# Attention feeding a softmax-gated MLP on one core: query and key pairs 2 to 9 split once and multiplied as row tiles, with w_out, part of the first output and idle transposes moved

**Profile.** How to read it: one execution, slowest core, us unless ns; L and a number is a source line. 1 busy time by engine, 2 the same in 40 slices (tenths; PEclk the granted TensorE clock), 3 DMA queues, 4 the chain that set the end, 5 groups by cost and what they waited for, 6 DMA issues and landing times.

```text
span 439.2 us, 5988 instructions
## 1 busy us (share of the span) xinstructions
PE 420.7 (96%) x2116; PEld 314.6 (72%) x2116; DVE 289.3 (66%) x479; ACT 254.5 (58%) x291; POOL 184.2 (42%) x210
## 2 busy tenths in 40 slices
PE   4799999859999999999999999999999999999997
PEld 1233366547677769778687777876877878889997
DVE  6788899999666947656676666676676650654440
ACT  5999897745686657466464646667556612122221
POOL 2087746858763373561735608356080003220000
PEclk9999999988999999999999999999999999999999
DMA  7846531364332331231322313223210000001011
GB/s 218 210 139 215 152 112 57 104 176 137 107 116 67 105 100 43 82 102 50 96 59 82 102 40 93 75 81 103 63 40 19 18 19 36 1 0 38 18 37 54
DMA packets 25902, 36.97 MB, mean 84 GB/s; under 512 B 4368, under 2 KB 24080, under 8 KB 25872
## 3 DMA queue, kind: packets, MB, share of 16 engines
q1 hardware_dynamic: 25728, 36.59, 28.1%
q10 hardware_dynamic: 144, 0.00, 0.0%
HBM read 31.07 MB, written 5.51 MB: 83 GB/s over the span
## 4 chain that ended last, share of the span: by engine, by line
PE 83%; DVE 11%; issue 2%; ACT 2%; DMA 1%; SPq 0%; DVEq 0%; ACTq 0%
PE pv_ps L742 14%; PE out_ps L818 8%; PE h_ps L782 7%; PE out_ps L820 7%; PE out_ps L819 7%; PE h_ps L784 7%; PE h_ps L783 7%; PE s_ps L730 5%; PE s_ps L731 5%; DVE tile_sum L554 4%; PE s_ps L727 4%; PE s_ps L794 3%; DVE wout_lo L607 2%; ACT p L451 1%; PE pv_ps L820 1%
## 5 line engine op out<-in xcount | busy, mean ns | idle before, releaser
L451 ACT ACTIVATE p<-s_ps,cap_sb 112x896 f32<-112x896 f32 x96 | 96.3, 1003 | 76.8 <-PE s_ps L731 69.0
L554 DVE TRANSPOSE_TENSOR_REDUCE tile_sum<-p 128x28 f32<-128x896 f32 x96 | 105.9, 1105 | 34.1 <-ACT p L457 33.6
L457 ACT ACTIVATE p<-p,cap_sb 112x896 f32<-112x896 f32 x96 | 109.1, 1137 | 3.0
L742 PE MATMUL pv_ps<-p,v 112*64 112x448 f32 x384 | 77.5, 545 | 0.0
L818 PE MATMUL out_ps<-wout_hi,lnt_lo 128*128 128x384 f32 x168 | 58.8, 350 | 0.4 <-ACT out_rows L491 0.4
L730 PE MATMUL s_ps<-q_mix,k_lo 128*112 128x448 f32 x144 | 54.1, 376 | 5.1 <-POOL q_mix L363 4.8
L820 PE MATMUL out_ps<-wout_hi,lnt_hi 128*128 128x384 f32 x168 | 57.3, 341 | 0.0
L819 PE MATMUL out_ps<-wout_lo,lnt_hi 128*128 128x384 f32 x168 | 57.3, 341 | 0.0
L742 PEld LDWEIGHTS pv_ps<-p,v 112*64 112x64 f32 x384 | 25.4, 136 | 42.8 <-issue 42.5
L782 PE MATMUL h_ps<-win_hi,x_lo 128*128 128x512 f32 x132 | 54.8, 415 | 0.5 <-POOL x_lo L396 0.5
L731 PE MATMUL s_ps<-q_mix,k_hi 128*112 128x448 f32 x144 | 53.2, 369 | 0.0
(11 more groups left out here) (114 smaller groups left out, 660.3 us busy)
## 6 DMA issues: line engine op xcount, KB each, us to landing
q_raw<-qT SPq DMA_DIRECT2D x72, 112.0 KB, 2.6
k_raw<-kT SPq DMA_DIRECT2D x72, 112.0 KB, 2.6
v<-vP SPq DMA_DIRECT2D x48, 112.0 KB, 2.2
out<-out_rows SPq DMA_DIRECT2D x28, 192.0 KB, 1.9
solu<-w_in SPq DMA_DIRECT2D x6, 512.0 KB, 3.7
out_rows<-w_out SPq DMA_DIRECT2D x4, 384.0 KB, 3.2
wout_odd<-w_out SPq DMA_DIRECT2D x4, 384.0 KB, 3.3
x_ring<-qT SPq DMA_DIRECT2D x6, 224.0 KB, 3.2
```

The costliest lines, as they stand in the source:

```text
L451: act.activation(p[group % PROBS][0:QT, :, :], score_bank(group)[0:QT, :, 0:S], ACT.Tanh, scale=cap_sb[0:QT, 3:4]).then_inc(tanh_done, 1)
L457: act.activation(rows, rows, ACT.Exp, bias=cap_sb[0:QT, 4:5], scale=cap_sb[0:QT, 1:2]).then_inc(exp_done, 1)
L554: dve.tensor_reduce(tile_sum[:, g, :], p[group % PROBS][:, :, :].rearrange("p e (b j) -> p (e b) j", j=32), AX.X, ALU.add, apply_transpose ...
L742: last = pe.matmul(pv_ps[e * D:(e + 1) * D, 0:S], v[n % 2][:, e, g, :], probs[0:QT, e, :], start=(g == 0), stop=(g == NQ - 1))
```

**Old kernel.**

| what | value |
|---|---|
| time, median of 3 | 440.36 us |
| the profiled execution's own time | 440.98 us |
| its span | 439.2 us |
| TensorE busy | 420.7 us (96%) |
| VectorE busy | 289.3 us (66%) |
| ScalarE busy | 254.5 us (58%) |
| GpSimd busy | 184.2 us (42%) |
| tanh of one group (line 451), mean of 96 | 1003 ns |
| exp of one group (line 457), mean of 96 | 1137 ns |
| sum of one group (line 554), mean of 96 | 1105 ns |
| GpSimd: low part of k (line 357), mean of 36 | 1257 ns |
| GpSimd: low part of q, 64 rows (line 363), mean of 36 | 1185 ns |

**Reference program.**

```python
scores = cap * np.tanh(scale * np.matmul(q, k.transpose(0, 1, 3, 2)) / cap)
scores = scores - np.max(scores, axis=-1, keepdims=True)
attn = np.exp(scores)
attn = attn / (np.sum(attn, axis=-1, keepdims=True) + 1e-09)
x = np.matmul(attn, v)             # then heads side by side: 1792 x 768
h = x @ w_in
e = np.exp(h - np.max(h, axis=-1, keepdims=True))
solu = h * (e / (np.sum(e, axis=-1, keepdims=True) + 1e-09))
ln = (solu - mean(solu)) / np.sqrt(var(solu) + 1e-06) * g_ln
out = ln @ w_out
```

**Patch.** Pairs 2 to 9 are now loaded once, both heads side by side on the 128 rows, split once by GpSimd (rounded k and q, then the low parts), and multiplied as three matmuls a head on that head's 64 rows, the two heads in turn. Pairs 10 on keep the doubled form. The slots of w_out's splits move to 19, 23, 24, 27, 32, 33, 35, 36; the matmuls of rounds 1 and 2 are dealt out anew, and of tile 0's output, chunks 4 to 7 of the first half and all of the second stand in round 2. The copy of tile 0's first half waits for seven chunks of w_out instead of eight. TensorE transposes the identity eight times ahead of the first scores, and four times more in slots 1 to 4, 6 and 7; nothing reads these.

```diff
+
+EARLY = 2
+LATE = 10
...
 TAIL = len(ROUND) - 1
 IN_TILE_0 = {11: [(0, 0)], 12: [(0, 1)], 15: [(1, 0)], 16: [(1, 1)], 19: [(2, 0)], 20: [(2, 1)], 23: [(3, 0)], 24: [(3, 1)],
              26: [(4, 0)], 27: [(4, 1)], 28: [(5, 0), (5, 1)]}
-IN_0 = {1: {(0, 0): (0, 1), (2, 0): (2, 3), (3, 0): (4, 5)},
-        2: {(2, 1): (0,), (3, 0): (1, 2, 3), (4, 0): (4, 5)},
+IN_0 = {1: {(0, 0): (0,), (2, 0): (1, 2), (3, 0): (3,), (4, 0): (4, 5)},
+        2: {(2, 0): (0,), (4, 0): (1, 2, 3), (5, 0): (4, 5)},
         6: {(0, 0): (0, 1), (0, 1): (2, 3), (1, 0): (4, 5)},
         7: {(0, 0): (0, 1), (0, 1): (2, 3), (1, 0): (4, 5)}}
 TURN = {1: (3, 1), 2: (4, 1), 6: (1, 1), 7: (1, 1)}
-IN_1 = {1: {(4, 0): (0, 1), (6, 0): (2, 3), (7, 0): (4, 5)},
-        2: {(5, 0): (0, 1), (6, 0): (2, 3, 4), (7, 0): (5,)},
+IN_1 = {1: {(6, 0): (0, 1), (7, 0): (2, 3), (8, 0): (4, 5)},
+        2: {(6, 0): (0, 1, 2), (7, 0): (3, 4, 5)},
         6: {(1, 1): (0,), (2, 0): (1, 2), (2, 1): (3, 4), (3, 0): (5,)},
         7: {(2, 0): (0, 1), (2, 1): (2, 3), (3, 0): (4, 5)}}
-OUT_0 = {1: {(8, 0): (0, 1, 2), (10, 0): (3, 4, 5), (11, 0): (6, 7)},
-         2: {(7, 1): (0, 1), (8, 0): (2, 3, 4, 5), (9, 0): (6, 7)},
+OUT_0 = {1: {(10, 0): (0, 1), (11, 0): (2, 3)},
+         2: {(8, 0): (0, 1, 2, 3), (9, 0): (4, 5), (10, 0): (6, 7)},
          6: {(3, 0): (0,), (3, 1): (1, 2, 3), (4, 0): (4, 5), (4, 1): (6, 7)},
          7: {(3, 1): (0, 1), (4, 0): (2, 3, 4), (4, 1): (5, 6, 7)}}
 OUT_1 = {1: {},
-         2: {(10, 0): (0, 1, 2, 3), (11, 0): (4, 5, 6, 7)},
+         2: {(10, 1): (0, 1), (11, 0): (2, 3, 4, 5, 6, 7)},
          6: {(5, 0): (0, 1, 2, 3), (5, 1): (4, 5, 6, 7)},
          7: {(5, 0): (0, 1), (5, 1): (2, 3), (6, 0): (4, 5), (6, 1): (6, 7)}}
-OUT_TILE_0 = {(0, 0): (0, 1, 2, 3), (1, 0): (4, 5), (2, 0): (6, 7)}
+
+REST_0 = {(0, 0): (4, 5, 6), (1, 0): (7,)}
+REST_1 = {(2, 1): (0, 1, 2), (3, 0): (3, 4, 5, 6, 7)}
 
 
...
 TURN_SLOT = [ROUND[t] + TURN[form(t)][0] for t in range(1, TAIL)]
-OUT_0_SLOT = [ROUND[t] + max(OUT_0[form(t)])[0] for t in range(1, TAIL)]
-OUT_1_SLOT = [ROUND[2] + max(OUT_TILE_0)[0]] + [ROUND[t + 1] - 1 for t in range(2, TAIL)]
+OUT_0_SLOT = [ROUND[2] + max(REST_0)[0]] + [ROUND[t] + max(OUT_0[form(t)])[0] for t in range(2, TAIL)]
+OUT_1_SLOT = [ROUND[2] + max(REST_1)[0]] + [ROUND[t + 1] - 1 for t in range(2, TAIL)]
 
 WIN_SLOT = [3, 7, 11, 15, 19, 23]
-WOUT_SLOT = [21, 25, 28, 29, 31, 33, 35, 36]
-FIRST_BATCH = NQ * PLAIN + NQ
-
-
-def split_slot(n):
-
-    return {PLAIN: 9, PLAIN + 1: 17}.get(n, NQ * (n - 1))
+WOUT_SLOT = [19, 23, 24, 27, 32, 33, 35, 36]
+FIRST_BATCH = NQ * PAIRS_PER_BATCH + NQ
+
+
+def split_slots(n):
+
+    first = NQ * (n - 1) - (n < PAIRS_PER_BATCH)
+    return first, first + (1 if n < LATE else 2)
 
 
...
-        def plain(n):
-
-            return tuple(x_ring[:, 2 * (n % 3) + i, S:RING] for i in range(2))
+        def raw(n):
+
+            if n < PAIRS_PER_BATCH:
+                return tuple(x_ring[:, 2 * (n % 3) + i, S:RING] for i in range(2))
+            return tuple(a[n % 2][:, :] for a in (q_raw, k_raw))
+
+        def halves(n):
+
+            j = n % 2
+            return q_mix[j][:, 0, :], q_mix[j][:, 1, :], k_hi[j][:, 0, :], k_lo[j][:, 0, :]
 
...
-            def load_plain(n):
-                if n >= 3:
+            def load_first(n):
+                if n >= EARLY + 3:
+                    sp.wait_ge(qk_split, splits_until(n - 3, 1))
+                elif n >= 3:
                     sp.wait_ge(scores_done, NQ * (n - 2))
-                for dst, src in zip(plain(n), (qT, kT)):
+                for dst, src in zip(raw(n), (qT, kT)):
                     sp.dma_start(dst, src[2 * n:2 * n + 2].rearrange("h d s -> (h d) s")).then_inc(plain_in[n % 3], 16)
 
-            def load_qk(n, e):
-                if n > PLAIN:
-                    sp.wait_ge(qk_split, splits_until(n - 1, e))
+            def load_once(n):
+                if n >= PAIRS_PER_BATCH + 2:
+                    sp.wait_ge(qk_split, splits_until(n - 2, 1))
+                for dst, src in zip(raw(n), (qT, kT)):
+                    sp.dma_start(dst, src[2 * n:2 * n + 2].rearrange("h d s -> (h d) s")).then_inc(qk_in[n % 2], 16)
+
+            def load_twice(n, e):
+                sp.wait_ge(qk_split, splits_until(LATE - 2 + e if n == LATE else n - 1, e))
                 for half in range(2):
                     rows = slice(half * D, half * D + D)
                     sp.dma_start(q_raw[e][rows, :], qT[2 * n + e]).then_inc(qk_in[e], 16)
...
-                if g == 3 and n + 3 < PLAIN:
-                    load_plain(n + 3)
+                if slot - 1 in WIN_SLOT[:-1]:
+                    load_win(WIN_SLOT.index(slot - 1) + 1)
+                if slot - 2 in WOUT_SLOT[:-2]:
+                    load_wout(WOUT_SLOT.index(slot - 2) + 2)
+                if g == 3 and n + 3 < PAIRS_PER_BATCH:
+                    load_first(n + 3)
                 if g == 2 and n > 0 and n + 1 < PAIRS:
                     load_v(n + 1)
-                for m in range(PLAIN + 1, PAIRS):
-                    if slot == split_slot(m - 1) + 1:
-                        load_qk(m, 0)
-                    if slot == split_slot(m - 1) + 3:
-                        load_qk(m, 1)
-                if slot in WIN_SLOT[:-1]:
-                    load_win(WIN_SLOT.index(slot) + 1)
+                for m in range(PAIRS_PER_BATCH, LATE):
+                    if slot == (8 + 2 * (m - PAIRS_PER_BATCH) if m < PAIRS_PER_BATCH + 2 else split_slots(m - 2)[1] + 1):
+                        load_once(m)
+                for m in range(LATE, PAIRS):
+                    for e in range(2):
+                        if slot == NQ * (m - 2) + 2 * e + 1:
+                            load_twice(m, e)
                 if slot == 12:
                     load_wout(0)
...
 
+            def split_first(n):
+                (q, k), (q_hi, _, k_hi_, k_lo_) = raw(n), halves(n)
+                if n < PAIRS_PER_BATCH:
+                    pool.wait_ge(plain_in[n % 3], 32 * (n // 3 + (n % 3 > 0)))
+                else:
+                    pool.wait_ge(qk_in[n % 2], 32 * ((n - PAIRS_PER_BATCH) // 2 + 1))
+                if n >= EARLY + 2:
+                    pool.wait_ge(scores_done, NQ * (n - 1))
+                if n > EARLY:
+                    pool.wait_ge(qk_split, splits_until(n - 1, 1))
+                settle()
+                pool.tensor_scalar(k_hi_, k, 1.0, 1.0, ALU.mult, ALU.mult).then_inc(qk_rounded, 1)
+                pool.tensor_scalar(q_hi, q, 1.0, 1.0, ALU.mult, ALU.mult).then_inc(qk_rounded, 1)
+                pool.wait_ge(qk_rounded, 2 * (n - EARLY) + 1)
+                pool.tensor_tensor(k_lo_, k, f32(k_hi_), ALU.subtract).then_inc(qk_split, 1)
+
+            def split_second(n):
+                (q, _), (q_hi, q_lo, _, _) = raw(n), halves(n)
+                pool.wait_ge(qk_rounded, 2 * (n - EARLY) + 2)
+                pool.tensor_tensor(q_lo, q, f32(q_hi), ALU.subtract).then_inc(qk_split, 1)
+
...
@@ -422,15 +463,17 @@
                 for c in range(DC):
                     if slot == NQ * c + 6:
                         split_x01(c, slot)
-                for n in range(PLAIN, PAIRS):
-                    if slot == split_slot(n):
-                        round_qk(n, 0)
-                        split_k(n, 0)
-                        split_q(n, 0)
-                    if slot == split_slot(n) + 2:
-                        round_qk(n, 1)
-                        split_k(n, 1)
-                        split_q(n, 1)
+                for n in range(EARLY, LATE):
+                    if slot == split_slots(n)[0]:
+                        split_first(n)
+                    if slot == split_slots(n)[1]:
+                        split_second(n)
+                for n in range(LATE, PAIRS):
+                    for e in range(2):
+                        if slot == split_slots(n)[e]:
+                            round_qk(n, e)
+                            split_k(n, e)
+                            split_q(n, e)
                 if slot in WOUT_SLOT:
                     round_wout(WOUT_SLOT.index(slot), slot + 0.5)
             split_x(TAIL, GROUPS)
...
                 if t > 0:
                     act.wait_ge(out_stored[n], 16 * t)
                 if t == 0:
-                    act.wait_ge(wout_split, FC)
+                    act.wait_ge(wout_split, FC - 1)
                 act.copy(out_sb[n], out_bank(t, n)).then_inc(out_copied, 1)
 
             act.dma_start(cap_sb[:, 0:1], cap).then_inc(cap_in, 16)
...
@@ -711,7 +754,7 @@
                     pe.wait_ge(q_first, 16)
                 elif n == 0:
                     pe.wait_ge(k_rest, 16)
-                elif n < PLAIN:
+                elif n < EARLY:
                     pe.wait_ge(plain_in[n % 3], 32 * (n // 3 + (n % 3 > 0)))
                 elif g == 0:
                     pe.wait_ge(qk_split, splits_until(n, 1))
@@ -720,13 +763,21 @@
                 elif group >= 2:
```

(91 more changed lines are left out.)

**Estimate beforehand.** TensorE was taken to bound pairs 2 to 5, VectorE to be the nearest limit from 60 to 110 us; gains of 2.8 + 0.6 + 3.6 + 3 - 2 = 8 us gave 432.4 us, range 428 to 437.

**Outcome.** The kernel now needs 1.4% more time.

| | median | runs |
|---|---|---|
| before | 440.19 us | 4 (437.7 to 440.48) |
| after | 445.08 us | 4 (444.46 to 446.1) |

The ratio after to before is 1.0138 (95% interval 1.0114 to 1.0162): slower, where 8 us faster was forecast. By the medians the change costs 4.9 us, by the ratio some 6 us; the two profiled executions lie 4.35 us apart (440.98 and 445.33 us, spans 439.2 and 443.5 us). The profiled execution before is one of its kernel's slower ones (mean granted clock 0.992; 16 of 37 later executions had 0.999 or more and took 438.0 to 438.8 us), so what is measured against its trace from slot 37 on flatters the other kernels by some 2 us.

A forecast was written before the change was run, and what follows sets the result against it.

The forecast's parts named there:

- row tiles: Scores of pairs 2 to 9: three rounded products about 0.6 us a group, 0.34 less in pairs 2 to 5.
- fewer splits: GpSimd splits each pair once, so pair 9's 4.79 us wait and 2.5 us at half clock go; 3.6 us gained.
- warm-up transposes: Ahead of the first scores: idle transposes should halve those scores' 1.85 us, some 0.6 us gained.
- later first output: Half of tile 0's first output half moves behind: 12 matmuls of 384 columns, 0.17 us each, 2 us lost.
- w_out's work is no longer waited for before round 2: Before round 2: GpSimd's w_out work no longer holds anything up, worth perhaps 3 us.
- the nearest limit from 60 to 110 us: From 60 to 110 us VectorE is closest to bounding the kernel, 9.69 and 9.79 of 10 us busy.
- the limit of pairs 2 to 5: In pairs 2 to 5 ScalarE takes over from TensorE, 8.56 us a pair: 4 x 0.7 = 2.8 us gained.
- these 7.3 us: Pair 9's 4.79 us wait plus some 2.5 us at half clock; VectorE's load allows about half, 3.6 us.
- The rival named in the forecast: Rounded products of two heads don't overlap: 1.1 us a group, 0.2 to 0.3 more over 32 groups; near 446 us; slower 0.05.

**Why the prediction was wrong.**

The forecast was 8 us faster, from row tiles, fewer splits, warm-up transposes and a later first output; the kernel became slower, 445.08 against 440.19 us (ratio 1.0138).

**The main cause is the new timetable, not the row tiles.** With w_out's slots, the deal of the MLP's matmuls and the copy's wait as in the kernel before, and row tiles, single split, loads and transposes kept, the kernel took 435.81 us, 0.9945 of the kernel before. The new timetable thus costs 1.93%, 8.5 us, and turns a gain of 2.4 us into the loss. Two parts of it count most: with w_out's split slots alone put back the ratio is 1.0031 (4.7 us regained), with tile 0's output alone put back 1.0043 (4.2 us). Both also shorten one later wait, that for pair 10's split at slot 40, so the two sizes overlap there: that they add up to 8.9 us, near 8.5, does not show that nothing else costs time.

**The step that failed: "w_out's work is no longer waited for before round 2, worth perhaps 3 more".** This term had no wait behind it, and left out a cost. In the kernel before TensorE's waits of 0.3 us or more from 90 to 120 us are 4.79, 0.32 and 0.40 us, none of them for w_out: the last remainder ended at 109.56 us, and the copy that waits for all eight started at 112.62, straight behind ScalarE's own work. And the forecast did not ask what the earlier w_out work stands in front of. VectorE was named as the nearest limit from 60 to 110 us (9.72 of 10 us busy from 60 to 70 before), and two further w_out remainders were then put on it in slots 24 and 25, ahead of slot 26's scaling, which makes pair 5's x; that scaling started at 67.76 us, and at 63.11 with w_out's slots put back. Tile 0's last input matmuls, in slot 28, wait for that x, and with them everything behind them in TensorE's order: TensorE stood 3.15 us, and the next matmuls ran at half pace. Between the products with v of slots 25 and 29 the changed kernel lost 5.6 us. In the same way GpSimd's rounding of a w_out chunk stood between the halves of pair 7's split, for which TensorE waited 1.39 us just before. With the second to fourth w_out slot moved, so that these remainders stand behind the scaling, the wait fell to 0.66 us and the product with v of slot 29 came 6.1 us earlier; half of that was lost again as a 2.65 us wait for tile 0's exp, since the same work then stood ahead of the maximum which that needs, and the kernel took 442.26 us. On VectorE, 97% busy here, early work had no free place, only a choice of what it delayed.

The remainders were also slow where they had been put. VectorE's timeline of the changed kernel:

```profile
61.94 1.94 DVE L650 SCALAR_TENSOR_TENSOR wout_lo<-wout_odd,gain_sb,wout_hi 128x768 fp32r<-128x768 f32 x1
...
93.90 0.98 DVE L650 SCALAR_TENSOR_TENSOR wout_lo<-wout_odd,gain_sb,wout_hi 128x768 fp32r<-128x768 f32 x1
```

and GpSimd's at the time of the first:

```profile
61.91 1.15 POOL L379 TENSOR_TENSOR k_lo<-k_raw,k_hi 128x448 fp32r<-128x448 f32 x1
```

The one that began 0.03 us after GpSimd's subtraction of 1.15 us took 1.94 us, the other 0.98. The Trainium skill, page "SBUF — State Buffer", section "SBUF: two separate sides", says that VectorE with two SBUF inputs and GpSimd take a shared port pair in turn, each for a whole instruction; the 0.96 us between 1.94 and 0.98 agree with waiting out most of that subtraction. No run here took the GpSimd work away from beside it.

**The size of the moved output.** Twelve matmuls moved behind were counted as 2 us lost. With the whole of tile 0's output put back, both halves and the copy's wait, the kernel took 440.67 us, 4.2 us better (0.0095). Between the products with v of slots 41 and 53 the changed kernel lost 5.0 us: it has 15 more matmuls there (27 of tile 0's output instead of 12), 2.6 us at the 0.175 us from start to start that such matmuls show, and two waits of 0.53 and 1.35 us, the longer because the second half of tile 1's output now follows its first half at once and waits for that half's copy out of PSUM, which ScalarE makes. That is 4.5 of the 5.0 us. The forecast also charged nothing for where the work came from: ahead of slot 40 TensorE waits for others anyway, so the same matmuls cost it nothing there: with the output put back, the product with v of slot 41 came 1.7 us earlier, behind 15 more matmuls. From the product with v of slot 53 (163.71 us) to 380 us it is busy without a gap, and nothing gives the time back.

**A wait that moved.** That the 4.79 us wait for pair 9's split would go was right, and from the product with v of slot 33 to that of slot 37 the change won 7.3 us. But 5.2 us were lost again by slot 41, and with the timetable of before put back the same stretch won only 2.7 us: there a 3.75 us wait for ScalarE took the place of the old one, behind VectorE, busy 19.48 of 20 us. So the forecast, which let VectorE's load take half of these 7.3 us, was near. What it missed is pair 10, which still has the doubled form (q and k in both halves of the rows, split head by head): the second head's split stands on GpSimd behind tile 1's inverse root, and that waits for VectorE's statistics (4.26 us). TensorE waited 3.90 us for this split at slot 40 and ran at half clock behind it. With this split one slot earlier the kernel took 441.8 us (ratio 1.0073), 2.9 us better.

**Row tiles: right in kind, too large.** The heads do overlap: six rounded products take 0.79 us. That is 0.15 less than the plain 0.94, not 0.34, and hardly a gain over the doubled form, whose four products started 0.81 to 0.91 us before what follows them. The forecast took three full-length steps of 0.2 us; the starts show more. TensorE's timeline of the changed kernel:

```profile
25.66 0.46 PE L776 MATMUL s_ps<-q_mix,k_hi 64*112 64x448 f32 x2
25.96 0.36 PE L776 MATMUL s_ps<-q_mix,k_lo 64*112 64x448 f32 x2
26.16 0.37 PE L776 MATMUL s_ps<-q_mix,k_hi 64*112 64x448 f32 x2
26.46 0.39 PE L803 MATMUL pv_ps<-part_sum,fold 128*128 128x14 f32 x2
```

The steps are 0.30, 0.20 and 0.30 us: a pair of products takes 0.20, and going into and out of the row tiles 0.1 each. Behind full-row matmuls, too, the row tiles start with a step of 0.30 us (27.00 to 27.30), the doubled form with 0.20 (64.47 to 64.67 in the kernel before). The Trainium skill, page "TensorEngine Tiling (Array Packing)", section "Tiling Modes", says that changing the tiling mode drains the engine; the steps of 0.30 against 0.20 us agree. ScalarE did become the limit of pairs 2 to 5, as forecast (9.83 of 10 us busy from 30 to 40 us), at 8.69 us a pair; won by slot 25 were 1.9 us, not 2.8.

**The warm-up transposes gave nothing** of the 0.6 us forecast: the first score group took 1.85 us with eight transposes ahead of it, as without. The granted clock reads 1.00 from 0 to 10 us in both profiles, so these show no slow clock there to lift; why this group takes twice the usual 0.94 us stays open.

**The rival named in the forecast came to nearly the right time for a wrong reason.** It had the kernel end near 446 us because rounded row tiles would not overlap, at 1.1 us a group. They overlap, at 0.79 us.

The half clock was part of the price of both stalls. From the first input matmul behind the wait for x to the product with v of slot 29 the changed kernel took 5.06 us, and 3.08 with three w_out slots moved and the clock at 1.00: 2.0 us. From slot 40's first score to the product with v of slot 41 it took 5.85 us, and 3.41 with pair 10's split earlier and the clock at 1.00 (4.96 less a wait of 1.55 us): 2.4 us.

What stays open: some 0.5 us of the loss between slots 41 and 53, and how the three regained amounts (4.7, 4.2 and 2.9 us, more than the 8.5 of the whole timetable) share the wait at slot 40.

**What to carry to other kernels.**

Before work is moved earlier on an engine that is nearly full, list what comes behind it in that engine's queue and who waits for that; the cost is the delay of the most urgent of these, not the work's own time. Work that is moved out of a stretch in which an engine waits anyway into one in which it never does costs its full time, with nothing to win it back. A gain from a wait that goes needs a row that shows the wait. And time the good part alone: here the row tiles and the single split with the old timetable were worth 0.55%, hidden under a timetable that cost 1.93%.

**What the runs showed of the hardware.**

What a wait costs TensorE beyond its own length depends on whether the clock falls, from its upper level of 2.4 GHz to 1.2 GHz (a granted clock of 1.00 or 0.50), and on when. In the changed kernel the clock was already down when the 3.90 us wait at slot 40 ended (0.50 from 109 to 110 us), and stayed down behind it:

```profile
110.00:115.00 5.00, 5.00 (x15) 4.65 (x16) 4.76 (x8) 2.14 (x2) 4.84 (x5) 0.50 0.32 92
```

With the second to fourth of w_out's split slots moved to 25, 26 and 29, TensorE waited 3.89 us in the same place, for the same split. The scores behind it ran at full pace, the first in 0.46 us instead of 0.72, and the clock fell 1.1 us after the restart, among the output matmuls:

```profile
106.71 0.46 PE L781 MATMUL s_ps<-q_mix,k_lo 128*112 128x448 f32 x1 [3.89 <-POOL q_mix L404]
...
107.62 0.38 PE L869 MATMUL out_ps<-wout_hi,lnt_lo 128*128 128x384 f32 x1
107.80 0.52 PE L870 MATMUL out_ps<-wout_lo,lnt_hi 128*128 128x384 f32 x1
```

```profile
108.00:109.00 1.00, 1.00 (x4) 1.00 (x4) 1.00 (x2) 0.97 (x2) 1.00 (x2) 0.50 0.64 156
```

From the first score to the next product with v it took 5.85 us in the first case, 4.93 here, and 3.41 where the clock stayed up: two waits of one length were followed by 2.4 and 1.5 us of loss. Nor does the longer wait always cost more. In the same run a wait of 2.65 us at slot 30 was followed by the full clock, and with all of w_out's slots put back one of 2.09 us at slot 38 by a granted clock of 0.50; the stretches behind the two waits:

```profile
75.00:85.00 10.00, 9.96 (x59) 5.89 (x57) 9.52 (x22) 9.55 (x11) 6.06 (x6) 1.00 0.09 20
```

```profile
98.00:104.00 6.00, 6.00 (x23) 4.28 (x23) 5.86 (x12) 4.44 (x5) 3.29 (x5) 0.50 0.38 113
```

So a stall's price is read from the granted clock of the stretch behind it, and not from its length.
